# Level 2 of the attention scores in column tiles, and the steps of the next half spread over one more slot

**Profile.** The page is one execution under the profiler, slowest core; times in us unless marked ns, Lnnn a source line. Parts: engine busy times, 40 slices in busy tenths (PEclk is TensorE's granted clock), DMA queues, the critical chain, the costliest instruction groups (busy, mean ns, idle before and its releaser), DMA issues.

```text
span 1398.2 us, 25455 instructions
## 1 busy us (share of the span) xinstructions
PE 1346.9 (96%) x10333; PEld 1252.6 (90%) x10333; DVE 907.7 (65%) x1356; ACT 569.1 (41%) x975; POOL 633.7 (45%) x719
## 2 busy tenths in 40 slices
PE   7789999999989898999999999999999999999999
PEld 6789898998989898998999999999999999999998
DVE  7786847576656766356666666666666666666666
ACT  5563534444444444345323333233332343333431
POOL 8777656565565647366311221221212553444430
PEclk9999999999999999999999999999999999999999
DMA  9534343343425250121101010101101102222111
GB/s 158 110 98 64 84 53 88 45 97 41 101 31 111 26 116 5 63 68 63 34 12 34 23 34 12 35 12 35 34 12 57 46 25 87 71 68 68 52 52 45
DMA packets 240197, 79.28 MB, mean 57 GB/s; under 512 B 189136, under 2 KB 238544, under 8 KB 240080
## 3 DMA queue, kind: packets, MB, share of 16 engines
q1 hardware_dynamic: 240080, 77.66, 24.4%
HBM read 67.83 MB, written 9.78 MB: 56 GB/s over the span
## 4 chain that ended last, share of the span: by engine, by line
PE 79%; POOL 13%; issue 4%; ACT 1%; DVE 1%; DMA 0%; SPq 0%; POOLq 0%; ACTq 0%; DVEq 0%
PE bank L1888 10%; PE bank L1886 10%; PE bank L1887 10%; PE bank L1822 9%; PE bank L1823 9%; PE bank L1821 9%; POOL k_T L759 4%; POOL g_l L823 4%; PE bank L1794 3%; PE bank L1551 3%; PE bank L1553 3%; PE bank L1552 3%; PE bank L1795 3%; PE bank L1796 3%; PE bank L1606 2%
## 5 line engine op out<-in xcount | busy, mean ns | idle before, releaser
L1500 DVE SCALAR_TENSOR_TENSOR acc<-bank,p_n,acc 128x384 f32<-128x384 f32 x384 | 235.7, 614 | 67.7 <-PE bank L1888 62.9
L823 POOL TENSOR_TENSOR g_l<-sig,g_h 128x384 fp32r<-128x384 f32 x128 | 162.5, 1270 | 209.5 <-ACT g_h L1066 209.5
L1888 PE MATMUL bank<-w_h,h_l 128*128 128x384 f32 x768 | 257.2, 335 | 0.0
L1886 PE MATMUL bank<-w_h,h_h 128*128 128x384 f32 x768 | 257.0, 335 | 0.0
L1887 PE MATMUL bank<-w_l,h_h 128*128 128x384 f32 x768 | 256.9, 334 | 0.0
L1484 DVE TENSOR_TENSOR bank<-bank,x_copy 128x512 f32<-128x512 f32 x192 | 124.6, 695 | 166.0 <-ACT x_copy L1163 102.4
L1823 PE MATMUL bank<-xs,we_l 128*128 128x512 f32 x528 | 206.4, 391 | 0.0
L1822 PE MATMUL bank<-xs,we_h 128*128 128x512 f32 x528 | 206.3, 391 | 0.0
L1821 PE MATMUL bank<-xs,we_h 128*128 128x512 f32 x528 | 205.4, 389 | 0.7 <-issue 0.7
L874 POOL TENSOR_TENSOR we_l<-we_raw,we_h 128x384 fp32r<-128x384 f32 x96 | 96.6, 1037 | 214.8 <-ACT we_h L1131 214.8
L1163 ACT ACTIVATE x_copy<-bank 128x512 f32<-128x512 f32 x144 | 86.1, 598 | 221.4 <-PE bank L1823 221.1
(11 more groups left out here) (153 smaller groups left out, 2438.6 us busy)
## 6 DMA issues: line engine op xcount, KB each, us to landing
we_raw<-in_moe_w SPq DMA_DIRECT2D x32, 384.0 KB, 4.0
w_raw<-in_moe_w SPq DMA_DIRECT2D x32, 384.0 KB, 3.3
v_sb<-in_v SPq DMA_DIRECT2D x48, 96.0 KB, 2.7
x_dram<-work SPq DMA_DIRECT2D x8, 576.0 KB, 3.2
x_raw<-x_dram SPq DMA_DIRECT2D x12, 384.0 KB, 4.5
f_raw<-in_f_logit SPq DMA_DIRECT2D x56, 72.0 KB, 2.1
q_raw<-in_q SPq DMA_DIRECT2D x56, 72.0 KB, 2.2
k_raw<-in_k SPq DMA_DIRECT2D x56, 72.0 KB, 2.0
```

Source lines behind the costliest of these rows:

```text
L823: pool.tensor_tensor(g_l[:, j % RING, :], sig[:, j % 2, :], g_h[:, j % RING, :].bitcast(F32), ALU.subtract).then_inc(gl_ready, 1)
L1500: dve.scalar_tensor_tensor(acc[:, pr * TT + i, :], y_bank[y % 3][:, 0:DM], p_n[:, col:col + 1], acc[:, pr * TT + i, :], ALU.mult, ALU.add) ...
L1886: pe.matmul(dst, hh, wh, start=f == 0, stop=False)
L1888: last = pe.matmul(dst, hl, wh, start=False, stop=f == 1)
```

**Old kernel.**

| what | value |
|---|---|
| time, median of 3 runs | 1397.67 us (1397.41 to 1398.16) |
| the profiled execution's own time | 1400.24 us |
| its span | 1398.2 us |
| TensorE matmul busy | 1346.9 us (96%) |
| VectorE busy | 907.7 us (65%) |
| GpSimd busy | 633.7 us (45%) |
| ScalarE busy | 569.1 us (41%) |
| mean granted TensorE clock | 0.994 |

**Task.**

```python
# gated linear attention, B=4, H=8, S=768, D=48, all float32
for t in range(S):
    state = f[:, :, t, :, None] * state + einsum('bhd,bhde->...', k[t], v[t])
    y[:, :, t] = einsum('bhd,bhde->bhe', q[:, :, t], state)     # f = sigmoid(f_logit)
x = y reshaped to (3072, 384)
x = (g := h * sigmoid(1.702 * h)) @ w_out,  h = x @ w_in        # w_in 384x2048, w_out 2048x384
out = sum_e p[:, e] * (relu(x @ w1[e]) @ w2[e])                 # 4 experts, 384 -> 1024 -> 384
```

**Modification.** Level 2 joins the levels whose product is computed in tiles of output rows (`tiles_of_level`: four small matmuls in place of one of 128x128). The steps of the next half stand in other slots: levels 2 to 6 in slots 4, 5, 7, 8, 9 (before: 4, 5, 6, 7, 8), the decay of q is a step of its own (`q_fade`) that can stand ahead of the copies of its level, the cross products of the quads are three steps of their own, and `k_rows`, `y`, `update`, `x` and the preparation of the half after stand one slot later (the last `x` now in the last slot, 17). GpSimd's last two cross products stand ahead of `gelu_low` in slot 9, where its last level's fade stood first in slot 8.

```diff
-    TILED = (3, 4, 5)
+    TILED = (2, 3, 4, 5)
...
-    plan[3] = [("quad", "gate"), ("state", 0)]
-    for L in range(FIRST, LEVELS):
-        plan[4 + L - FIRST].append(("level", L))
-    plan[4] += [("quad", "diagonal")]
-    plan[5] += [("quad_sum", "diagonal"), ("quad_fade", 0)]
-    plan[6] += [("quad", "odd"), ("quad_sum", "odd")]
-    plan[7] += [("quad_fade", 1), ("quad", "cross")]
-    plan[8].insert(0, ("quad_sum", "cross"))
-    plan[9] += [("k_rows", 0)]
-    plan[10] += [("band", c) for c in range(CH)]
+    plan[3] = [("quad", "gate"), ("state", 0), ("q_fade", 2)]
+    plan[4] = [("quad", "diagonal"), ("level", 2), ("quad_fade", 0), ("q_fade", 3)]
+    plan[5] = [("level", 3), ("quad_sum", "diagonal")]
+    plan[6] = [("quad", "odd"), ("q_fade", 4), ("quad_sum", "odd"), ("quad_fade", 1)]
+    plan[7] = [("level", 4), ("q_fade", 5)]
+    plan[8] = [("cross", 0), ("level", 5), ("cross_sum", 0)]
+    plan[9] = [("q_fade", 6), ("level", 6), ("cross_sum", 1), ("cross_sum", 2)]
+    plan[10] = [("k_rows", 0)] + [("band", c) for c in range(CH)]
     for c in range(CH):
-        plan[11 + 2 * c] += [("y", c), ("update", c)]
-        plan[12 + 2 * c] += [("k_rows", c + 1)] * (c + 1 < CH) + [("x", c)]
-    plan[12] += [("next_sigmoid", 0)]
-    plan[13].insert(0, ("next_turn", 0))
-    plan[14] += [("next_decays", 0)]
-    plan[15] += [("next_decays", 1)]
-    LAST_LEVEL = 4 + LEVELS - 1 - FIRST
+        plan[12 + 2 * c] += [("y", c), ("update", c)]
+        plan[13 + 2 * c] += [("k_rows", c + 1)] * (c + 1 < CH) + [("x", c)]
+    plan[13] += [("next_sigmoid", 0)]
+    plan[14].insert(0, ("next_turn", 0))
+    plan[15] += [("next_decays", 0)]
+    plan[16] += [("next_decays", 1)]
+    LAST_LEVEL = 9
...
                     if slot == LAST_LEVEL:            # GpSimd
-                        step("level", LEVELS - 1, n1, a, b)
+                        step("cross", 1, n1, a, b)
+                        step("cross", 2, n1, a, b)
                     if 1 <= slot <= FT:
                         gelu_low(n, slot - 1)
                     for s in plan[slot]:
-                        if s != ("level", LEVELS - 1):
-                            step(*s, n1, a, b)
+                        step(*s, n1, a, b)
...
+                if s == "q_fade":                      # VectorE; left out of its "level"
+                    L = c
+                    dve.wait_ge(decay_ready, n * LEVELS + L)
+                    dve.wait_ge(split_ready, (n * (LEVELS - FIRST) + L - FIRST + 1) * 2 * CH)
+                    second = halves(q_T, L, 1)
+                    dve.tensor_tensor(second, second, spread(decay[L], L, 0), ALU.mult).then_inc(qf_ready, CH)
```

More of the change, by code:

```diff
@@ L358, in moe_of_attention_kernel @@
     plan[2] = [("level", 1)]
-    plan[3] = [("quad", "gate"), ("state", 0)]
-    for L in range(FIRST, LEVELS):
-        plan[4 + L - FIRST].append(("level", L))
-    plan[4] += [("quad", "diagonal")]
-    plan[5] += [("quad_sum", "diagonal"), ("quad_fade", 0)]
-    plan[6] += [("quad", "odd"), ("quad_sum", "odd")]
-    plan[7] += [("quad_fade", 1), ("quad", "cross")]
-    plan[8].insert(0, ("quad_sum", "cross"))
-    plan[9] += [("k_rows", 0)]
-    plan[10] += [("band", c) for c in range(CH)]
-    for c in range(CH):
-        plan[11 + 2 * c] += [("y", c), ("update", c)]
-        plan[12 + 2 * c] += [("k_rows", c + 1)] * (c + 1 < CH) + [("x", c)]
-    plan[12] += [("next_sigmoid", 0)]
-    plan[13].insert(0, ("next_turn", 0))
-    plan[14] += [("next_decays", 0)]
-    plan[15] += [("next_decays", 1)]
-    LAST_LEVEL = 4 + LEVELS - 1 - FIRST
+    plan[3] = [("quad", "gate"), ("state", 0), ("q_fade", 2)]
[6 more added lines that the diff above has]
+    plan[10] = [("k_rows", 0)] + [("band", c) for c in range(CH)]
+    for c in range(CH):
+        plan[12 + 2 * c] += [("y", c), ("update", c)]
[4 more added lines that the diff above has]
+    plan[16] += [("next_decays", 1)]
+    assert FIRST == 2 and LEVELS == 7
+    LAST_LEVEL = 9
     all_steps = [("transpose", "gate"), ("decays", 0)] + [s for slot in plan for s in slot]
@@ L777, in step @@
                             .then_inc(quad_product, 1)
-                if s == "quad" and c == "cross":
+                if s == "cross" and not fine(n):
                     pool.wait_ge(quad_faded, (n - 1) * 3 + 3)
[L781 to L789, removed]
+                    pool.wait_ge(small_ready, (n - 1) * 3 * CH + CH + c + 1)
+                    for j in range(2):
+                        done = pool.tensor_tensor(
+                            prod[c].rearrange("p (s j t d) -> p s j t d", s=2, j=2, t=2)[:, :, j, :, :],
+                            q_quad[:, c, j, 2:4, :].unsqueeze(1).broadcast_to([P, 2, 2, D]),
+                            k_quad[:, c, j, 0:2, :].unsqueeze(2).broadcast_to([P, 2, 2, D]), ALU.mult)
+                    done.then_inc(quad_product, 1)
                 if s == "y":
@@ L1266, in step @@
                                       AX.X, ALU.add).then_inc(diag_ready, 1)
-                if s in ("quad_fade", "quad_sum", "band") and fine(n):
+                if s in ("quad_fade", "quad_sum", "cross_sum", "q_fade", "band") and fine(n):
                     return
@@ L1284, in step @@
                 if s == "quad_sum":
-                    done = (n - 1) * 3 * CH + ["diagonal", "odd", "cross"].index(c) * CH
+                    done = (n - 1) * 3 * CH + ["diagonal", "odd"].index(c) * CH
                     for ch in range(CH):
@@ L1292, in step @@
                             src = prod[ch][:, 0:CHUNK_COLS // 2].rearrange("p (j k d) -> p j k d", j=2, k=2)
-                        if c == "cross":
-                            dst = small[:, 0:2, ch, :, 2:4]
-                            src = prod[ch].rearrange("p (s j t d) -> p s j t d", s=2, j=2, t=2)
                         dve.wait_ge(quad_product, done + ch + 1)
                         dve.tensor_reduce(dst, src, AX.X, ALU.add).then_inc(small_ready, 1)
+                if s == "cross_sum":
+                    dve.wait_ge(quad_product, (n - 1) * 3 * CH + 2 * CH + c + 1)
+                    dve.tensor_reduce(small[:, 0:2, c, :, 2:4],
+                                      prod[c].rearrange("p (s j t d) -> p s j t d", s=2, j=2, t=2), AX.X, ALU.add)\
+                        .then_inc(small_ready, 1)
+                if s == "q_fade":
[4 more added lines that the diff above has]
+                    dve.tensor_tensor(second, second, spread(decay[L], L, 0), ALU.mult).then_inc(qf_ready, CH)
                 if s == "band":
@@ L1317, in step @@
                     m = 1 << L
-                    if L:
-                        dve.wait_ge(decay_ready, n * LEVELS + L)
                     if fine(n):
+                        if L:
+                            dve.wait_ge(decay_ready, L)
                         second = q_T[:, :].rearrange("p (r c b a m) -> p r c b a m", r=PAIRS, c=CH, a=2, m=m)
@@ L1334, in step @@
                             dve.tensor_tensor(part, part, by, ALU.mult).then_inc(qf_ready, 1)
[L1335 to L1339, removed]
                     if L >= SQUARE:
```

**Outcome.** The kernel now needs 2.3% more time.

The change made the kernel slower: 1430.78 us (1425.72 to 1432.98, 4 runs) against 1397.91 us (1397.41 to 1400.68, 4 runs) for the kernel before. The ratio is 1.0226, 95% interval 1.0196 to 1.0256, so 33 us more where 27 us less was predicted.

A forecast was written before the change was run, and what follows sets the result against it. TensorE was taken to set the time in the seven stages where feed-forward runs beside attention: 1397.7 - 11.5 (tiles) - 15 (20 us of waits removed, 5 added) = 1371 us, with 8 chances in 10 for 1362 to 1383.

The forecast's parts named there:

- The tiles: Level 2 in tiles should cost what level 3 costs: about 1.65 us less TensorE work per half, 11.5 us in seven.
- The waits that should vanish: TensorE's waits at levels 4, 5, 6 and the second product, 28.9 us together, of which 20 us would be removed.
- The new waits: Small added waits, 5 us: at level 3, behind diagonal products put before its fade, and at the seam of two halves.
- the seam of two halves: Where the last x and VectorE's transposes meet the next half's first products; shares 5 us of new waits with level 3.
- The opposite outcome: Seam and late bands stall TensorE 4 us per half, 28 us: about 1399 us; chance of slower 0.04.

**Why the prediction was wrong.**

The main cause of the slower time is slot 4, the slot in which a half's level 2 stands. The change put the three diagonal products of the quads ahead of level 2's fade of k on GpSimd, and the first fade of the quads, which needs those products, one slot earlier on VectorE, ahead of the next fade of q and the next product for g. So work that nobody needed soon, and that depends on transfers, stood in front of work that TensorE needed within one slot. Level 3 waited 32.0 us in seven halves. With level 2's fade first on GpSimd and the quad fade back in slot 5, all else as changed, the kernel took 1399.94 us, 0.9996 of the kernel before on the same chip, where the changed kernel stood at 1.0226: the whole loss came back. The fade first alone gave 1416.01 us, since part of the wait then moved to VectorE. The quad fade back in slot 5 alone was not run.

**The tiles.** The forecast of 11.5 us less for level 2 in tiles was right: level 2 fell from 2.84 to 1.04 us, and with that edit alone the kernel took 1387.89 us, 10.7 us less than before.

**The waits that should vanish.** The forecast was that spreading the levels removes 20 of 28.9 us of waits. Levels 4 and 6 and the second product lost 12.9 us (6.3 + 3.9 + 7.8 before, 0.4 + 0.5 + 4.2 after), level 6 by luck, since its wait had been forecast to stay or grow. Level 5's wait hardly fell, from 10.9 to 8.8 us. Putting the fade of q ahead of level 4's copies on VectorE was to free it, but VectorE now waited 1.55 us for ScalarE's split of q and then did the second fade of the quads, 3.0 us, which the change had moved from slot 7 to slot 6, ahead of those copies. The term of 20 us measured 15.0, too large by 5 us.

**The new waits: the step that failed.** The prediction named the place, level 3 behind the diagonal products, and gave it and the seam of two halves 5 us together. It gave no working for that, and it doesn't say when the quads land: their transfers are not in it. Level 3 alone measured 32.0 us. With the quads issued 3.2 us earlier GpSimd waited for none of them, and level 3 still waited 17.1 us, 2.4 us a half: so about half is the order, three products and a fade against one slot, and the rest the late quads. In one half the last k quad was issued 3.3 us after level 2 had begun, GpSimd waited 3.0 us for it, and level 3 5.3 us. The seam, where the first product waits for VectorE, took 5.0 us more than before, 2.7 of them in the two halves in which VectorE waited for the k blocks. Another 5.9 us went to two weight pieces of the first of the seven stages.

**Late transfers.** The queue of transfers needs about 47 us from a half's cross sums to the next half's last k quad, before and after, and the change ended the cross sums later in the half. That alone is a small cost: with slot 4 put right as above, issuing the quads ahead of v took the kernel from 1399.94 to 1396.19 us. In the changed kernel the same edit gave 20.9 us (1409.92 us), because level 3's fade stood behind the wait. So the gain of one repair depends on the other, and the two can't be added.

**The clock.** The prediction left it out. After a wait of 5.3 us TensorE was granted 0.50 until 4.5 us into its work, and nine products of the second layer behind level 3 took 3.05 us (326.94 to 329.99) where they took 1.67 us in the kernel before (379.85 to 381.52). The mean granted clock fell from 0.994 to 0.982. What it cost shows in TensorE's busy time. The span grew by 31.3 us, from 1398.2 to 1429.5. TensorE's idle time in it, the span less its busy time, grew by 28.4 us (51.3 to 79.7). Its busy time grew by 2.9 us (1346.9 to 1349.8) although the tiles alone had taken 12.0 us from it (to 1334.9, mean clock 0.996). So the same instructions took 14.9 us more than with the tiles alone. That this is the clock is an estimate: the slow stretches read so, but no run changed the clock by itself.

**What stays open.** With slot 4 put right and the quads early the kernel took 1396.19 us, 8.3 us more than with the tiles alone (some 7.5 us by the ratios, 0.9973 against 0.9919, since the two ran on different chips). So the rest of the new order brought nothing on balance. Against the tiles alone, levels 4 and 6 lost 13.7 us of waits, while the levels' wait for VectorE's copies went from 2.9 to 12.6 us and the first product's from 1.6 to 10.7 us, and the mean clock was 0.991 against 0.996. Each of the six waits of level 5, 2.1 us long, comes behind the second fade of the quads, 3.0 us on VectorE in slot 6, so that move is the first suspect; it was not tried by itself, nor was any other of the remaining moves.

The opposite outcome had been named: stalls at the seam and late bands, 28 us in all, with a time of about 1399 us and a chance of 0.04 for slower. The time measured is 32 us above that one, and the place was mostly another: the seam took 5.0 us more, and the bands held VectorE 15.0 us in all, but no wait of TensorE in the lists is put down to them.

**What to carry to other kernels.**

Before moving a step in a software pipeline, read two things for it: when its input lands, and what stands behind it on the same in-order engine. A step that waits for a transfer goes behind whatever the bottleneck engine needs next; and where buffers are freed by one stage and refilled for the next, count the queue of transfers as a chain of its own, from the step that frees to the step that reads, and keep its slack when that step moves. Change one thing at a time: the one number that put level 2 among the tiled levels was worth 10.7 us, and the reordering around it hid that.

**What the runs showed of the hardware that was not expected.**

The issue of transfers was itself long: 47 us of a half of 77 us passed between the cross sums and the last k quad on one queue, at 0.53 us per transfer of v (3.18 us for six) and 0.57 us per transfer of the k blocks (9.15 us for sixteen). Moving six issues behind sixteen others was worth 20.9 us in the changed kernel and 3.7 us where nothing urgent stood behind the wait.

A wait cost TensorE more than its length: after 5.3 us idle the granted clock was 0.50 for the first 4.5 us of work, and nine products alone took 1.4 us longer. It was so behind each of level 3's seven waits (2.6 to 5.4 us), with 2 to 6 us at 0.50; with the quads issued ahead of v the waits were 2.4 to 2.6 us, the clock stayed at 1.00 behind three of the seven, and TensorE's busy time fell by 6.5 us.
